# Expert attention in units of 128 queries of one expert instead of 64 queries of two

### What is the reference?

```python
    for e in range(E):                       # E = 4, Hd = 64
        q = x @ wq[e]
        k = x @ wk[e]
        v = x @ wv[e]
        scores = scale * (q @ k.transpose(0, 2, 1))
        causal = np.triu(np.ones((S, S), dtype=bool), 1)
        scores = np.where(causal, -1000000000.0, scores)
        scores = scores - scores.max(-1, keepdims=True)
        a = np.exp(scores)
        a /= a.sum(-1, keepdims=True) + 1e-09
        ye = a @ v @ wo[e]
        ...
            out += mask[..., None] * w[:, :, kk:kk + 1] * ye
```

### Which lines change?

A unit ("duo") is now 128 queries of one expert, done for both experts of a pair in one step: 12 duos in a batch instead of 24 units. Queries stand densely, one expert on partitions 0 to 63 and the other on 64 to 127, so GpSimd writes no zeros. The scores of expert e take the 64 rows of the array that hold it; the matmuls of the two experts alternate, each into banks of its own. A wide duo (over 512 keys) takes all four score banks, a narrow one two, in one of two slots. The transposes of both experts form one run of groups of four blocks; one reduction gives both maxima of a narrow duo. Order, waits and the steps on the three engines follow:

```diff
-ORDER = [11, 5, 10, 0, 9, 1, 8, 2, 7, 3, 6, 4]
-UNITS = NT * E // 2
-QUADS = UNITS // 4
+DUOS = [(3, 0), (2, 0), (5, 0), (5, 1), (4, 0), (4, 1), (3, 1), (2, 1), (1, 0), (1, 1), (0, 0), (0, 1)]
+ND = len(DUOS)
+DUO_SLOT = [1, 1, 0, 0, 0, 0, 0, 1, 0, 1, 0, 1]
+def duo_width(d):
+    return P * (DUOS[d][0] + 1)
...
+def scores_before(d):
+    if d == 0 or duo_width(d) > 512 or d == 1:
+        return d
+    return max(d - 1, 6)
...
+        def scores_of(d, e, a, z):
+            if duo_width(d) > 512:
+                start = 512 - duo_width(d) // 2
+                return bank(2 * e, start + a, start + z)
+            return bank(2 * DUO_SLOT[d] + e, a, z)
...
-            def open_queries():
-                for part in (q_hi, q_lo):
-                    for par in range(2):
-                        off = slice(QT * (1 - par), QT * (1 - par) + QT)
-                        nc.gpsimd.memset(part[D * par:D * par + D, :, :, off].bitcast(F32), 0.0
-                                         ).then_inc(q_opened, 1)
...
-                for par in range(2):
-                    r = slice(D * par, D * par + D)
-                    nc.scalar.activation(q_hi[r, pair, :, QT * par:QT * par + QT],
-                                         bank(q_bank(pair), 0, S)[r, :].rearrange("p (t q) -> p t q", t=NT), copy,
-                                         scale=SCALE).then_inc(q_hi_made, 1)
+                nc.scalar.activation(q_hi[:, pair, :], bank(q_bank(pair), 0, S), copy, scale=SCALE
+                                     ).then_inc(q_hi_made, 1)
...
+                for step in range(ND + 2):
+                    groups = list(range(use_end[step - 1] if step else 0, use_end[step])) if step < ND else []
+                    for e in range(2):
+                        if groups:
+                            duo_evacuate(b, groups.pop(0))
+                        if step + 1 < ND:
+                            duo_exp(b, step + 1, e)
+                    for k in groups:
+                        duo_evacuate(b, k)
+                    if 0 <= step - 2 < ND:
+                        y_high(b, step - 2)
...
+            def duo_max(b, d):
+                w = duo_width(d)
+                if w > 512:
+                    for e in range(2):
+                        dve.wait_ge(s_done, b * 2 * ND + (2 * d + e + 1))
+                        nc.vector.tensor_reduce(neg_max[:, d % 2, e:e + 1], scores_of(d, e, 0, w), AX.X, ALU.max,
+                                                negate=True).then_inc(neg_max_made, 1)
+                else:
+                    dve.wait_ge(s_done, b * 2 * ND + (2 * d + 2))
+                    nc.vector.tensor_reduce(neg_max[:, d % 2, :], scores_of_both(d), AX.X, ALU.max,
+                                            negate=True).then_inc(neg_max_made, 2)
...
+            def duo_scores(b, d):
+                i, pair = DUOS[d]
+                w = duo_width(d)
+                q = slice(P * i, P * i + P)
+                if d > 0:
+                    pe.wait_ge(p_ready, b * 2 * ND + 2 * scores_before(d))
+                for a, z in cuts(w):
+
+                    for n, (qs, ks) in enumerate(((q_hi, k_hi), (q_hi, k_lo), (q_lo, k_hi))):
+                        for e in range(2):
+                            h = slice(D * e, D * e + D)
+                            mm(scores_of(d, e, a, z), qs[h, pair, q], ks[h, pair, a:z], start=(n == 0),
+                               stop=(n == 2 and z != w), skip_group_check=True)
+                for e in range(2):
+                    mm(scores_of(d, e, w - P, w), ident_b[:], causal[:], start=False, stop=True,
+                       skip_group_check=True).then_inc(s_done, 1)
...
-                for step in range(2, UNITS + 3):
-                    if step < UNITS:
-                        unit_scores(b, step)
-                    if 1 <= step - 2 < UNITS:
-                        unit_transpose(b, step - 2)
-                    if 0 <= step - 3 < UNITS:
-                        unit_values(b, step - 3)
-                    if step % 4 == 3 and step >= 7:
-                        y_transpose(b, step // 4 - 1)
+                for step in range(ND + 1):
+                    if step + 1 == 2:
+
+                        pe.wait_ge(q_lo_made, b * 2 + 2)
+                        pe.wait_ge(k_lo_made, b * 4 + 4)
+                    if step + 1 < ND:
+                        duo_scores(b, step + 1)
+                    if step < ND:
+                        duo_transpose(b, step)
+                    if 0 <= step - 2 < ND:
+                        y_transpose(b, step - 2)
+                    if 0 <= step - 1 < ND:
+                        duo_values(b, step - 1)
```

More of the change, by code:

```diff
@@ L40 @@
 V_RING = 3
-ORDER = [11, 5, 10, 0, 9, 1, 8, 2, 7, 3, 6, 4]
-UNITS = NT * E // 2
-QUADS = UNITS // 4
[L48 to L55, removed]
+DUOS = [(3, 0), (2, 0), (5, 0), (5, 1), (4, 0), (4, 1), (3, 1), (2, 1), (1, 0), (1, 1), (0, 0), (0, 1)]
[3 more added lines that the diff above has]
+    return P * (DUOS[d][0] + 1)
 def cuts(width):
     return [(0, width // 2), (width // 2, width)] if width > 512 else [(0, width)]
+def scores_before(d):
+    if d == 0 or duo_width(d) > 512 or d == 1:
+        return d
+    return max(d - 1, 6)
 def transpose_groups():
     uses, ends = [], []
-    for u in range(UNITS):
-        n = key_blocks(tile_pair(u)[0])
-        uses += [(u, a, min(a + 4, n)) for a in range(0, n, 4)]
+    for d in range(ND):
+        n = 2 * duo_width(d) // P
+        uses += [(d, a, min(a + 4, n)) for a in range(0, n, 4)]
         ends.append(len(uses))
@@ L75, in build @@
     uses, use_end = transpose_groups()
-    assert len(uses) % 2 == 0 and NT % Q_RING == 0 and NT % V_RING == 0 and NT % 2 == 0
+    assert len(uses) % 2 == 0 and ND % 2 == 0 and NT % Q_RING == 0 and NT % V_RING == 0 and NT % 2 == 0
     with ExitStack() as ctx:
@@ L119, in build @@
         xT_lo = sb("xT_lo", [P, KC, S], F32R)
[L121 to L126, removed]
+        qk_hi = sb("qk_hi", [P, KC, S], F32R)
+        qk_lo = sb("qk_lo", [P, KC, S], F32R)
+        q_hi, q_lo = qk_hi[:, 0:2, :], qk_lo[:, 0:2, :]
+        k_hi, k_lo = qk_hi[:, 2:4, :], qk_lo[:, 2:4, :]
+        y_all = value_buf[:, 0:NT * P].rearrange("p (i e d) -> p i e d", i=NI, e=E)
         v_exp = value_buf[:, NT * P:NT * P + NI * E * DV].rearrange("p (i e d) -> p i e d", i=NI, e=E)
@@ L159, in k_bank, with scores_of_both, duo_bank @@
         def k_bank(pair):
[L161 to L173, removed]
+            return 4 - 4 * pair
+        def scores_of(d, e, a, z):
[3 more added lines that the diff above has]
+            return bank(2 * DUO_SLOT[d] + e, a, z)
+        def scores_of_both(d):
+            return ps[:, 1024 * DUO_SLOT[d]:1024 * DUO_SLOT[d] + 1024].rearrange(
+                "p (e k) -> p e k", e=2)[:, :, 0:duo_width(d)]
+        def duo_bank(d):
+            return 6 + d % 2
         def q_bank(pair):
@@ L338, in _ @@
                     step(nc.gpsimd.memset(causal[:], 0.0))
-                    for par in range(2):
-                        for odd in range(2):
-                            select(causal[QT * par:QT * par + QT, odd, :], ALU.is_ge, NEG, QT * odd, [[-1, P]], 1)
+                    select(causal[:], ALU.is_ge, NEG, 0, [[-1, P]], 1)
                     pool.sem_inc(causal_made, 1)
@@ L348, in _ @@
                 pool.dma_start(v_stage[RANK * k:RANK * k + RANK, :], mix_v).then_inc(v_loaded, 16)
-            for par in range(2):
-                pool.dma_start(u_bd[D * par:D * par + D, :, par, :], mix_u.rearrange("(t q) r -> q t r", q=QT)
-                               ).then_inc(u_loaded, 16)
+            pool.dma_start(u_tok[:], mix_u.rearrange("(i q) r -> q i r", q=P)).then_inc(u_loaded, 16)
             pool.wait_ge(v_loaded, 64)
@@ L422, in k_high @@
                 nc.scalar.activation(k_hi[:, pair, t0:t1], bank(k_bank(pair), t0, t1), copy).then_inc(k_hi_made, 1)
[L424 to L447, removed]
+            def duo_exp(b, d, e):
+                w = duo_width(d)
+                if duo_width(d) > 512:
+                    act.wait_ge(neg_max_made, b * 2 * ND + (2 * d + e + 1))
+                else:
+                    act.wait_ge(neg_max_made, b * 2 * ND + (2 * d + 2))
+                if d >= 2 and e == 0:
+                    act.wait_ge(t_done, b * len(uses) + use_end[d - 2])
+                nc.scalar.activation(probs[:, d % 2, w * e:w * e + w], scores_of(d, e, 0, w), ACT.Exp,
+                                     bias=neg_max[:, d % 2, e:e + 1]).then_inc(p_ready, 1)
@@ new lines, in duo_evacuate, with y_high @@
+            def duo_evacuate(b, k):
+                d, a, z = uses[k]
+                act.wait_ge(t_done, b * len(uses) + (k + 1))
+                if a == 0 and d >= 2:
+                    act.wait_ge(pv_done, b * ND + (d - 1))
+                nc.scalar.activation(probsT[:, d % 2, P * a:P * z], bank(4 + k % 2, 0, P * (z - a)), copy
```

(189 more changed lines are left out.)

65 lines of the change are left out of this document (11 added, 54 removed).

### What did one profiled run look like?

How to read it: one execution, slowest core, us unless ns; L and a number is a source line. 1 busy time by engine, 2 the same in 40 slices (tenths; PEclk the granted TensorE clock), 3 DMA queues, 4 the chain that set the end, 5 groups by cost and what they waited for, 6 DMA issues and landing times.

```text
span 528.2 us, 10690 instructions
## 1 busy us (share of the span) xinstructions
PE 502.7 (95%) x3900; PEld 437.1 (83%) x3900; DVE 229.7 (43%) x526; ACT 206.8 (39%) x462; POOL 48.8 (9%) x62
## 2 busy tenths in 40 slices
PE   0899999999999999999979999999999999999995
PEld 0789988879888888888868898887888888888884
DVE  6886464652523232232275736555353223232320
ACT  0575237661422222222258713666342222222222
POOL 5785100000000000000310000000000000000004
PEclk9999999999999999999999999999999999999998
DMA  8796000100112212127555400001002212121103
GB/s 226 205 229 174 1 1 2 41 2 1 40 48 73 78 41 79 40 79 211 130 173 125 140 17 0 3 3 40 2 3 78 78 42 79 40 79 55 64 2 119
DMA packets 25197, 37.56 MB, mean 71 GB/s; under 512 B 14529, under 2 KB 15041, under 8 KB 25153
## 3 DMA queue, kind: packets, MB, share of 16 engines
q1 hardware_dynamic: 22656, 31.15, 21.2%
q0 software_dynamic: 864, 3.22, 2.0%
q10 hardware_dynamic: 1632, 2.62, 1.3%
HBM read 33.83 MB, written 3.15 MB: 70 GB/s over the span
## 4 chain that ended last, share of the span: by engine, by line
PE 92%; DVE 3%; DMA 1%; issue 1%; ACT 1%; SPq 0%; POOL 0%; POOLq 0%; PEldq 0%
PE ps L857 25%; PE ps L858 23%; PE ps L859 23%; PE ps L922 5%; PE ps L814 3%; PE ps L909 3%; PE ps L841 3%; PE ps L851 2%; PE ps L827 1%; DMA kT<-in_k_cols 1%; PE ps L938 1%; DVE k_win L578 1%; PE ps L930 1%; PE ps L817 1%; DVE probs L571 1%
## 5 line engine op out<-in xcount | busy, mean ns | idle before, releaser
L857 PE MATMUL ps<-q_hi,ff_hi 128*128 128x512 f32 (+1 forms) x256 | 86.4, 338 | 0.2
L858 PE MATMUL ps<-q_lo,ff_hi 128*128 128x512 f32 (+1 forms) x256 | 86.4, 337 | 0.0
L858 PE MATMUL ps<-h_lo,ff_hi 128*128 128x256 f32 (+1 forms) x256 | 86.4, 337 | 0.0
L857 PE MATMUL ps<-h_hi,ff_hi 128*128 128x256 f32 (+1 forms) x256 | 86.2, 337 | 0.0
L859 PE MATMUL ps<-q_hi,ff_lo 128*128 128x512 f32 (+1 forms) x256 | 86.0, 336 | 0.0
L859 PE MATMUL ps<-h_hi,ff_lo 128*128 128x256 f32 (+1 forms) x256 | 86.0, 336 | 0.0
L716 DVE SCALAR_TENSOR_TENSOR h_lo<-ps,h_hi 128x512 fp32r<-128x512 f32 x64 | 35.7, 558 | 79.3 <-ACT h_hi L466 79.3
L466 ACT ACTIVATE h_hi<-ps 128x512 fp32r<-128x512 f32 x64 | 31.4, 491 | 92.6 <-PE ps L859 92.6
L857 PEld LDWEIGHTS ps<-q_hi,ff_hi 128*128 128x128 f32 x256 | 48.6, 190 | 5.9 <-issue 0.5
L857 PEld LDWEIGHTS ps<-h_hi,ff_hi 128*128 128x128 f32 x256 | 48.6, 190 | 5.3
L859 PEld LDWEIGHTS ps<-q_hi,ff_lo 128*128 128x128 f32 x256 | 48.5, 189 | 5.3
(11 more groups left out here) (132 smaller groups left out, 867.2 us busy)
## 6 DMA issues: line engine op xcount, KB each, us to landing
stage<-in_w_ff SPq DMA_DIRECT2D x32, 512.0 KB, 3.7
v_win<-in_v_rows SPq DMA_DIRECT2D x24, 195.0 KB, 3.2
kT<-in_k_cols SPq DMA_DIRECT2D x8, 400.0 KB, 5.7
q_bd<-in_q_tiles SPq DMA_DIRECT2D x48, 64.0 KB, 4.0
value_buf<-in_v_cols SPq DMA_DIRECT2D x8, 384.0 KB, 7.0
out_t<-out_sb ACTq DMA_DIRECT2D x4, 512.0 KB, 2.8
stage<-in_w_in POOLq DMA_DIRECT2D x4, 386.0 KB, 4.8
stage<-in_w_out POOLq DMA_DIRECT2D x2, 256.0 KB, 4.8
```

The source lines that it names most:

```text
L857: mm(out, w_hi, x_hi, start=start, stop=False, skip_group_check=True)
L858: mm(out, w_hi, x_lo, start=False, stop=False, skip_group_check=True)
```

### How long did it take before?

| | before |
|---|---|
| time, median of three runs | 529.51 us (528.93 to 530.18) |
| span of the profiled execution | 528.2 us |
| PE busy | 502.7 us (95%) |
| PE weight loads | 437.1 us (83%) |
| DVE busy | 229.7 us (43%) |
| ACT busy | 206.8 us (39%) |
| GpSimd busy | 48.8 us (9%) |
| PE in the chain that ended last | 92% |
| mean granted TensorE clock | 0.997 of full speed |

### Faster or slower?

Run time went up by 2.7%.

The kernel after takes 543.66 us (median of four runs, 543.25 to 546.87), the kernel before 529.74 us in the same comparison: ratio 1.027, 95% interval 1.0247 to 1.0292.

A forecast was written before the change was run, and what follows sets the result against it. TensorE, without idle time, was taken as the bound. Of the matmul time removed, waits for exponentials and ACT's work left 4 us in the narrow duos; with a slower end 3.5 us a batch, 7 in all: 522.5 us, range 513.5 to 531.

The forecast's parts named there:

- the two halves of the array overlap: Score matmuls in expert attention: 64 rows each, both halves at the same time, takes 7.4 of about 14.8 us off each batch.
- fewer switches between kinds of matmul: TensorE in expert attention: half as many units mean fewer changes of matmul kind, an estimated 2 us saved.
- the wide duos gain next to nothing: Four wide duos: scores wait for both exponentials; 768 keys take about 5.1 us, against about 5.5 for two units before.
- the narrow duos are bound by ACT's own work: Eight narrow duos: ACT becomes the limit, about 3.2 us where two units took about 4.1; 4 us less over eight.
- a slower end: End of expert attention: a loss set against the narrow duos' 4 us, leaving 3.5 us a batch.
- The way to the other side: Halves do not overlap, each wide duo pays 1 us more, narrow ones gain little: about 533 us; chance of slower 0.18.

### Why was the prediction wrong?

The change was forecast to take 7 us off (522.5 us) and it added 14 (543.66 us for 529.74). Below, the stage is expert attention of one batch, from the end of the last query and key matmuls to the first matmul of the output projection: 44.49 and 44.51 us in the two batches before, 46.54 and 47.98 us after.

- **That the two halves of the array overlap was right, and so was its size.** Half of 14.8 us of score matmuls, 7.4 us a batch, was to go. TensorE's busy time in expert attention fell by 7.26 us, and pairs of 384 columns start 0.18 us apart. The Trainium skill, "TensorEngine Tiling (Array Packing)", Key Properties, says that different tiles can execute in parallel; the trace agrees.
- **That fewer switches between kinds of matmul save a further 2 us does not show.** The overlap alone accounts for the 7.26 us. What halving the number of units saves comes back elsewhere: from the last score matmul to the mask's matmul it is now 0.27 us (83.32 to 83.59) where it was 0.18 us (81.22 to 81.40 before), 12 times a batch, and each output is transposed by itself in 0.20 us (85.50 to 85.70) where two took 0.19 us (88.45 to 88.64 before). That is about 1.1 and 1.3 us a batch, an estimate from these starts.
- **That the wide duos gain next to nothing was right.** Scores that take all four banks wait for both exponentials of the duo before. About 5.1 us were forecast for a duo of 768 keys, and the steps took 4.53 and 4.76 us. TensorE idles 4.0 us a batch at these waits, as much as the halved scores of the wide duos save (about 3.9 us, an estimate: 44 of the 84 blocks of 3 x 128 columns, half of them at 0.46 ns a column). The Trainium skill, "TensorEngine Tiling (Array Packing)", PSUM Bottleneck, warns that after a fourfold speedup of TensorE the "PSUM copy may become bottleneck"; here the speedup of the scores is twofold, and what TensorE waits for are the exponentials that empty the score banks.
- **That the narrow duos are bound by ACT's own work, with steps of about 3.2 us instead of 4.1 and 4 us less a batch, was the first wrong step.** The 3.2 and the 4.1 us are those of a duo of 512 keys, the widest of the eight. The scores of successive narrow duos start 4.11, 3.49, 4.09, 2.80 and 3.11 us apart. In the first two of these steps TensorE's own work is the limit (busy 7.31 of 7.60 us), since the value products of wide duos fall there. From there to the end of the stage TensorE is busy for 11.47 of 16.12 us and ACT for only 9.09. What holds them up is the order in the queues: the copy of an old output stands behind two exponentials, its low part ahead of the next normalisation, and that ahead of the next maximum. Durations were added up engine by engine, and the loop across DVE and ACT was not followed. With the copy moved ahead of the exponentials, and nothing else changed, the stage took 44.52 us in the first batch, 2.0 us less of the 4.65 that TensorE idles in these steps and behind them, and the kernel 538.89 us (ratio 1.0161 for 1.027).
- **The start and the end of the stage were priced too low.** The forecast gave about 0.5 us a batch to a slower end and nothing to the start. Of the 9.71 us that TensorE idles in the stage, 2.04 are one wait near its start, for the exponentials that empty the banks for the first wide duo (part of the 4.0 us above), and 2.39 lie behind the last scores, where the last duos go through the other engines with nothing left to overlap; before, TensorE was busy all through the last 6.47 us. No run tried to shorten the end. So expert attention was not 3.5 us shorter but 2.05 and 3.47 us longer in the two batches.
- **TensorE's clock was not in the sum, and it is the larger part.** Before, TensorE was busy all through the stage at a granted clock of 1.00. After, it idled 9.71 of 46.54 us, 2.4 of them between 115 and 122 us, and then ran at a granted clock of 0.50, which is 1.2 of 2.4 GHz, for some 10 us: the matmuls that follow took 10.30 instead of 5.82 us, twice. That is 9.0 us of the 14; a further stretch at 0.57 inside the second batch's wide steps is most of the difference between its stage and the first batch's (1.4 us). With three extra matmuls in each gap of the narrow steps, which take no work off another engine and let nothing start earlier, the clock behind the stage stayed at 1.00, the following stretch took 5.70 us, and the kernel took 534.57 us (ratio 1.0071). The Trainium skill, "TensorE: Matmul & The Clock Gate", Part 1, has a hardware monitor of TensorE's activity set the clock to one of these two rates; the two rates are those of the trace, and the run with the extra matmuls agrees that activity decides.
- **The way to the other side was misnamed.** It was said to be two halves that do not overlap. They did; with one expert's score matmuls issued ahead of the other's, which takes half of the overlap away, it became worse still, 548.82 us (ratio 1.0337).

The main cause, then: the change takes 7.3 us a batch off TensorE in a stage whose length is then set by the banks, by the order in the queues of ACT and DVE and by the stage's end. The saving becomes idle time, the stage is 2 to 3.5 us longer, and behind the idle time the clock of what follows is halved (4.48 us a batch, 9.0 of the 14 us). With the copy and the exponentials reordered and the gaps filled, the kernel is level with the one before (531.46 us, ratio 1.0021, 0.9997 to 1.0044). How much of the idle time must go for the clock to hold without extra matmuls was not tried.

### What carries over to other kernels?

Before making the engine that bounds a stage faster, follow one round of each loop through the in-order queues of the others; adding up each engine's own work misses a copy that stands behind an exponential. Work saved on TensorE that turns into gaps can cost more than it saved, in the stretch behind: after such a change read the granted clock by stretch, not its mean (0.977 here). Also follow the first and the last unit of such a stage, where nothing hides a wait. A few extra matmuls into a free bank, in the idle time, tell in one run about how much of a loss is clock (with gaps made shorter by the early copy they cost 1.6 us a batch themselves).

### What did the runs show of the hardware?

- The granted clock fell without a long wait. The longest that the waits of the first batch show is 2.0 us, and the stretch ahead of the fall, 115 to 122 us, has TensorE busy for 4.61 of 7 us:

```profile
115.00:122.00 7.00, 4.61 (x49) 3.43 (x47) 3.81 (x19) 2.12 (x7) 0.00 (x0) 0.91 0.01 2
122.00:128.00 6.00, 6.00 (x30) 6.00 (x30) 0.72 (x2) 0.65 (x2) 0.00 (x0) 0.50 0.00 0
128.00:134.00 6.00, 6.00 (x28) 5.44 (x28) 0.94 (x2) 0.60 (x1) 0.00 (x0) 0.76 0.00 0
```

- The same waits do not always bring it: the wide steps of the first batch, with waits of 2.04 and 1.25 us, kept 1.00, and those of the second, also with one of 2.03 us, fell to 0.57 over 339 to 343 us:

```profile
339.00:343.00 4.00, 3.86 (x26) 3.25 (x28) 1.31 (x2) 0.44 (x2) 0.00 (x0) 0.57 0.00 0
```

  What decides it the runs do not show. Runs of the kernel with the early copy and the extra matmuls, in which such a fall comes and goes, differ by 1% (531.62 to 537.12 us).
- Matmuls on the two row halves overlap even when they are not issued in pairs: with one expert's six ahead of the other's six, three of each still ran at the same time, and the twelve took nine starts instead of six or twelve.
- A matmul on all 128 rows behind pairs on 64 rows starts 0.27 us after the last pair of 384 columns, where pairs are 0.18 us apart, and matmuls of the kernel before, all on 128 rows, kept 0.18 us at the same place.
